# The short token pair goes first instead of last in a fused attention and two-layer MLP kernel

**Profiler page.** The page is one execution under the profiler, slowest core; times in us unless marked ns, Lnnn a source line. Parts: engine busy times, 40 slices in busy tenths (PEclk is TensorE's granted clock), DMA queues, the critical chain, the costliest instruction groups (busy, mean ns, idle before and its releaser), DMA issues.

```text
span 1095.2 us, 13878 instructions
## 1 busy us (share of the span) xinstructions
PE 1083.5 (99%) x4888; PEld 901.3 (82%) x4888; DVE 820.9 (75%) x1251; ACT 577.9 (53%) x995; POOL 147.1 (13%) x166
## 2 busy tenths in 40 slices
PE   9999999999999999999999999999999999999998
PEld 8978777778887888887888887888888788898897
DVE  6898888886678776667887667877667877766876
ACT  8887655545554445454444455444555444545443
POOL 6341214410001110001110000110000111000000
PEclk9999999999999999999999999999999999999999
DMA  8724632454233334233333423332422333432430
GB/s 319 277 90 156 241 120 94 166 202 140 101 106 135 135 104 137 101 125 115 113 123 101 139 101 121 120 135 102 139 101 102 135 135 108 143 104 89 151 119 34
DMA packets 30437, 144.55 MB, mean 132 GB/s; under 512 B 3232, under 2 KB 4256, under 8 KB 30368
## 3 DMA queue, kind: packets, MB, share of 16 engines
q1 hardware_dynamic: 30368, 143.67, 37.9%
HBM read 119.14 MB, written 24.51 MB: 131 GB/s over the span
## 4 chain that ended last, share of the span: by engine, by line
PE 88%; DVE 5%; ACT 4%; issue 2%; DMA 0%; POOL 0%; DVEq 0%; SPq 0%; ACTq 0%; POOLq 0%
PE ps L1119 29%; PE ps L1123 28%; PE ps L1120 28%; PE ps L1147 2%; DVE u L872 1%; DVE ring L942 1%; ACT gp L597 1%; ACT blocks L603 1%; DVE u L866 1%; DVE blocks L878 1%; ACT ring L659 1%; PE ps L1143 0%; DVE second L919 0%; PE ps L1144 0%; PE ps L1142 0%
## 5 line engine op out<-in xcount | busy, mean ns | idle before, releaser
L1119 PE MATMUL ps<-yx,ring 128*128 128x512 f32 (+1 forms) x504 | 198.4, 394 | 4.9 <-DVE ring L942 2.4
L1123 PE MATMUL ps<-yx,ring 128*128 128x512 f32 (+1 forms) x504 | 194.6, 386 | 0.7 <-DVE yx L857 0.7
L1120 PE MATMUL ps<-yx,ring 128*128 128x512 f32 (+1 forms) x504 | 194.3, 386 | 0.0
L907 DVE TENSOR_TENSOR gp<-blocks,gp 128x512 fp32r<-128x512 f32 (+1 forms) x192 | 130.4, 680 | 73.9 <-ACT blocks L603 72.5
L621 ACT ACTIVATE gp<-second 128x512 fp32r<-128x512 f32 (+1 forms) x144 | 89.1, 623 | 134.4 <-DVE second L919 132.1
L597 ACT ACTIVATE gp<-blocks 128x512 fp32r<-128x512 f32 (+1 forms) x144 | 89.1, 619 | 131.7 <-DVE blocks L878 114.9
L1123 PE MATMUL ps<-gp,wo_hi 128*128 128x512 f32 (+1 forms) x384 | 148.0, 385 | 0.6 <-DVE gp L907 0.6
L1120 PE MATMUL ps<-gp,wo_lo 128*128 128x512 f32 (+1 forms) x384 | 147.9, 385 | 0.0
L1119 PE MATMUL ps<-gp,wo_hi 128*128 128x512 f32 (+1 forms) x384 | 147.9, 385 | 0.0
L866 DVE TENSOR_TENSOR u<-ps,s 128x512 f32<-128x512 f32 (+1 forms) x120 | 81.4, 678 | 87.0 <-PE ps L1123 73.1
L1119 PE MATMUL ps<-vx,ring 128*128 128x512 f32 (+1 forms) x336 | 130.7, 389 | 0.2 <-ACT blocks L603 0.2
(11 more groups left out here) (130 smaller groups left out, 1734.2 us busy)
## 6 DMA issues: line engine op xcount, KB each, us to landing
ring<-weight_slots SPq DMA_DIRECT2D x100, 896.0 KB, 4.5
weight_slots<-ring SPq DMA_DIRECT2D x20, 896.0 KB, 5.0
kq<-in_kq_dram SPq DMA_DIRECT2D x23, 512.0 KB, 5.1
v_raw<-in_v_dram SPq DMA_DIRECT2D x10, 512.0 KB, 4.8
out_dram<-second SPq DMA_DIRECT2D x5, 1024.0 KB, 8.8
piece<-in_w_out_dram SPq DMA_DIRECT2D x14, 256.0 KB, 3.3
w_in_raw<-in_w_in_dram SPq DMA_DIRECT2D x2, 1024.0 KB, 11.3
raw_gate<-in_w_gv_dram SPq DMA_DIRECT2D x6, 256.0 KB, 6.0
```

What stands on the lines that cost most here:

```text
L907: nc.vector.tensor_tensor(g_block(group, b, 1), block_tile(group, b), g_block(group, b, 0).bitcast(F32), ALU.subtract).then_inc(g_split, 1)
L1119: nc.tensor.matmul(acc, w_h, x_h, start=start, stop=False, skip_group_check=more)
L1120: nc.tensor.matmul(acc, w_l, x_h, start=False, stop=False, skip_group_check=more)
L1123: return nc.tensor.matmul(acc, w_h, x_l, start=False, stop=stop, skip_group_check=more)
```

**Starting point.**

| what | before |
|---|---|
| time, median of 3 runs (lowest to highest) | 1097.62 us (1097.15 to 1098.2) |
| the profiled execution: its own time; its span | 1096.97 us; 1095.2 us |
| granted TensorE clock in all 40 slices | 9 tenths or more |
| busy share of TensorE, VectorE, ScalarE, GpSimd | 99%, 75%, 53%, 13% |
| VectorE busy tenths, slices 1 to 9 | 6 8 9 8 8 8 8 6 6 |
| chain that ended last: TensorE, VectorE, ScalarE, issue | 88%, 5%, 4%, 2% |
| matmuls in all | 4888 |

**Computes.**

```python
qn = q / (norm(q, axis=1) + 1e-6); kn = k / (norm(k, axis=1) + 1e-6)
a = softmax(kn.T @ qn / tau)                # 256 x 256
x = (v @ a).reshape(6016, 256)
h = x @ w_in;  x = maximum(0.01 * h, h) @ w_out
gate = 1 / (1 + exp(-(x @ w_gate)));  val = x @ w_val
out = (gate * val) @ w_out2
```

**Modification.** The list of half sizes is turned round, so that the pair with 448 columns per half is the first one, and the pairs of 512 follow. The place of a pair in `v` and `out` is now the sum of the sizes ahead of it.

```diff
-    HALVES = [HALF_MAX] * (PAIRS - 1) + [(N - 2 * HALF_MAX * (PAIRS - 1)) // 2]
+    HALVES = [(N - 2 * HALF_MAX * (PAIRS - 1)) // 2] + [HALF_MAX] * (PAIRS - 1)
     LAST = PAIRS - 1
...
-    assert 2 * sum(HALVES) == N and 0 < HALVES[-1] <= HALF_MAX
+    assert 2 * sum(HALVES) == N and 0 < HALVES[0] <= HALF_MAX
...
     def columns(x, p):
-        at = 2 * HALF_MAX * p
+        at = 2 * sum(HALVES[:p])
         return x[:, at:at + 2 * HALVES[p]].rearrange("(c p) n -> p c n", p=P)
```

**Forecast.** The prediction took TensorE, busy 99% of the span, to bound the kernel; its terms 0.6 + 0.5 + 0.4 - 0.3 summed to +1.2 us, giving 1098.8 us, no change within 0.2%, with a range of 1095.8 to 1102.6.

**Effect.** The kernel now needs 0.6% more time.

With the short pair first the kernel takes 1104.16 us (median of 6 runs, 1103.84 to 1105.44) against 1097.53 us (6 runs on the same chip, 1096.34 to 1098.2): a ratio of 1.006, 95% interval 1.005 to 1.0071, some 6.6 us more. The profiled execution took 1105.07 us, with a span of 1103.3 us against 1095.2.

A forecast was written before the change was run, and what follows sets the result against it.

The forecast's parts named there:

- the hidden steps: First pair's hidden groups: no loss of their own in the sum, so taken to shrink with TensorE's work.
- four gate and value steps: First pair: VectorE's sums, products and slot low part set the end; each loses about 0.15 us, together 0.6 us.
- the turn between hidden and gate groups: First pair's step from hidden to gate groups, with its fixed weight work: may lose 0.5 us.
- the end: End of the kernel, now at 512 columns: three VectorE operations and a transfer grow, about 0.4 us together.
- the head: Start of the kernel, VectorE at nine tenths: smaller splits gain some 0.3 us.
- the way to a slower end: VectorE's fixed splits bind whole first pair; twelve steps lose 0.4 us each, about 1103 us; slower by over 0.2%: chance 0.35.
- The work moved: TensorE work of 756 matmuls per pair: first pair loses 18.4 us, last gains 18.4, if both are TensorE-bound.

**Why the prediction was wrong.**

The prediction said 1098.8 us, no change within 0.2%, with a range up to 1102.6; measured were 1104.16 us, slower by 0.5 to 0.7%.

**The main cause.** The first pair also prepares the weights for all pairs, on GpSimd, ScalarE and VectorE, and this work does not depend on the token columns. With 448 columns TensorE's share of a step shrinks and the preparation does not, so the first pair gave back 10.1 us in the trace, where the last pair and the end of the kernel cost 18.35 (16.8 to its last group's first sum, 1.55 behind it). Two results show it. With that preparation nearly left out (from the fifth weight slot and the second piece of each output weight on), the kernel takes 1090.82 us with the short pair first and 1090.80 us with it last: the difference is gone. And with the preparation whole but the short pair second, the kernel takes 1097.24 us against 1096.95 before, and the second pair gives back 17.8 us.

**The step that failed first: the sum had no term for the hidden steps.** It counted four gate and value steps, the turn between hidden and gate groups, the end and the head, and took the first pair's hidden steps to shrink with TensorE's work. But after the change the hidden groups from the third to the seventh came 9.7 to 10.4 us apart, where TensorE's 45 matmuls take 9.12. There 3.67 us were lost in the trace. With the pieces of the output weights split over a sixteenth of their width, the kernel took 1100.33 us: 3.4 us over the kernel before run beside it, where the change alone had cost 6.6. The prediction did name this mechanism, but only as the way to a slower end, outside its sum: fixed slot and weight splits on VectorE bind the first pair, twelve steps lose 0.4 us each, about 1103 us. In the hidden steps that is what happened. The rows to read it from were there. The page before has VectorE at eight tenths or more in every slice of the first pair (the table of the profile before gives six tenths for slices 8 and 9; the page has eight). And in three hidden groups of the kernel before VectorE was busy for 26.3 us of 30.7, of which 6 us were nine piece splits and 3.3 us three slot splits, none with token columns (stretch and length, then busy us and count of TensorE, its weight loads, VectorE, ScalarE, GpSimd, then clock, DMA share, GB/s):

```profile
90.47:121.17 30.70, 30.70 (x137) 25.45 (x136) 26.29 (x41) 22.00 (x39) 5.40 (x13) 1.00 0.42 138
```

The busy time alone would not have told. With the columns' share taken off it is about 24.5 us, an estimate from the lengths at 512 and 448 columns, and TensorE needs 27.4. What fills the rest is VectorE's waiting. In the same three groups of the kernel after, 30.4 us long with VectorE busy for 26.1, its trace has no wait of VectorE for TensorE, but 3.3 us of waits for ScalarE and 1 us of short gaps of 0.1 us each.

**The step that failed next: the gate and value steps were mis-sized, 3.6 us instead of 0.6.** The prediction took VectorE's sums, products and the slot's low part for the binding chain and scaled them. That estimate gives steps of about 14.4 us; measured were 15.3. It left out GpSimd's four sums for a slot. In the kernel before they ended in time; now a chain through them, ScalarE's slot part, ScalarE's 512-column split for the next pair and its copy sets the next group, and the sums also lie beside VectorE's low parts and lengthen them. With these sums over 16 of 128 columns the step took 14.15 us, near the prediction's figure, and the kernel 1100.1 us, 2.9 us over the kernel before.

The two runs give 3.2 and 3.7 us back, together more than the whole 6.6, and the turn's share is in neither, so the shares cannot simply be added. Each may also take away work that the kernel before was paying for: nearly all the preparation left out with the short pair last saved 6.1 us. Only the comparison of the two orders with the preparation left out is free of that.

**Collisions made it worse.** VectorE and GpSimd slowed each other. In the kernel before GpSimd's slot sums in a hidden step fell beside VectorE's sums (L866 and the two behind it), which read one operand from PSUM; in the kernel after VectorE was late, and they fell beside the piece splits, which read two from SBUF. The timeline of both engines, first the kernel before, then after:

```profile
109.73 0.68 DVE L937 TENSOR_TENSOR wo_lo<-piece,wo_hi 128x512 fp32r<-128x512 f32 x1
110.33 0.69 DVE L937 TENSOR_TENSOR w_lo<-piece,w_hi 128x512 fp32r<-128x512 f32 x1
110.93 0.68 DVE L866 TENSOR_TENSOR u<-ps,s 128x512 f32<-128x512 f32 x1
...
110.88 0.47 POOL L485 TENSOR_TENSOR raw_gate<-raw_gate 128x128 f32<-128x128 f32 x1 [8.35 <-PE ps L1123]
111.30 0.46 POOL L486 TENSOR_TENSOR raw_gate<-raw_gate 128x128 f32<-128x128 f32 x1
```

```profile
106.25 0.95 DVE L937 TENSOR_TENSOR wo_lo<-piece,wo_hi 128x512 fp32r<-128x512 f32 x1
107.13 0.95 DVE L937 TENSOR_TENSOR w_lo<-piece,w_hi 128x512 fp32r<-128x512 f32 x1
...
105.81 0.85 POOL L485 TENSOR_TENSOR raw_gate<-raw_gate 128x128 f32<-128x128 f32 x1 [6.56 <-PE ps L1123]
106.61 0.92 POOL L486 TENSOR_TENSOR raw_gate<-raw_gate 128x128 f32<-128x128 f32 x1
```

The same split takes 0.95 us instead of 0.68, the same sum 0.85 to 0.92 instead of 0.46. The Trainium skill, "SBUF — State Buffer", section "Who interferes with whom", says that a VectorE instruction with two SBUF inputs contends with a GpSimd instruction that reads SBUF; this trace agrees. No run took the collisions away alone: narrowing a piece or a sum takes away both them and plain work. But two traces let them be counted, as the run with GpSimd's sums narrow in the gate steps has the same work as the kernel after in these three hidden steps, and met fewer of them there:

| hidden step, first sum to first sum | kernel after: us, lengthened VectorE instructions | narrow sums in the gate steps: us, lengthened |
|---|---|---|
| fourth to fifth | 9.84, 1 | 9.57, 0 |
| fifth to sixth | 10.11, 2 | 9.84, 1 |
| sixth to seventh | 10.40, 3 | 10.11, 2 |

Each lengthened instruction adds 0.27 to 0.29 us to its step, and the one step without any took 9.57 us. So of the 3.0 us by which these three steps of the kernel after exceed TensorE's 27.4, about 1.6 are collisions and 1.4 are the plain fixed work, by this count. That 0.45 us a step is close to the 0.4 us that the prediction had named for its slower end.

**What held.** TensorE's matmuls moved as reckoned: with the preparation nearly left out a hidden group of the first pair took 10.20 us at 512 columns and 9.12 at 448, which is 0.227 and 0.203 us for each of 45. The work moved was put at 18.4 us, though 756 matmuls at the prediction's own rates give 18.1 with the rounded and 18.7 with the unrounded ones; the last pair and the end cost 18.35. The longer end was put at 0.4 us; with the short pair second, which has the same end, the kernel took 0.3 us more than before, with an interval that holds zero. The turn from hidden to gate groups was put at 0.5 us and lost 0.9. The head was to gain 0.3 us, and the first group's first sum came 0.28 us earlier; but it came 0.45 us later with the short pair second, whose head is that of the kernel before, so a gain of this size is not shown.

**What to carry to other kernels.**

Ask of each place in a loop which engine's work there scales with the tile and which does not. A short tile belongs where everything scales with it; in the iteration that also does one-time preparation it frees the bounding engine and nothing else, while the others keep their fixed work. A rate that TensorE still keeps does not show that the others keep up: compare with what the bounding engine's time will be after the change, for each of them, its busy time per group plus the waits for other engines that stand between its own instructions. Here VectorE's busy time alone would have fitted, and with its waits it did not.

**What the runs showed of the hardware.**

TensorE's granted clock fell in some executions, and in the profiled run of the kernel after it fell in the first pair. There TensorE stood still for 0.76 us, worked for some 1.6 us, and stood still for 2.04 us; windows of 1 us (stretch and length, then busy us and count of TensorE, its weight loads, VectorE, ScalarE, GpSimd, then the granted clock, DMA share, GB/s):

```profile
119.00:120.00 1.00, 0.24 (x2) 0.20 (x2) 0.79 (x3) 0.00 (x0) 0.00 (x0) 1.00 0.89 308
...
122.00:123.00 1.00, 0.00 (x0) 0.00 (x0) 0.79 (x2) 1.00 (x3) 0.00 (x0) 0.74 1.02 404
123.00:124.00 1.00, 0.54 (x2) 0.53 (x3) 1.00 (x2) 0.32 (x1) 0.00 (x0) 0.50 1.05 444
...
129.00:130.00 1.00, 1.00 (x6) 0.91 (x5) 0.12 (x1) 0.79 (x2) 0.92 (x3) 0.84 0.97 409
130.00:131.00 1.00, 1.00 (x7) 0.91 (x6) 0.63 (x1) 1.00 (x2) 0.18 (x1) 1.00 0.20 79
```

From 2.4 GHz it went to 1.2 and came back after some 7 us, and matmuls of 448 columns came 0.37 us apart instead of 0.20 in between. That took about 2.7 us of TensorE's time in this execution, an estimate from 15 matmuls at either spacing. Yet it cost little of the measured time: two of the six runs kept a mean clock of 1.000 and took 1103.9 and 1104.3 us, the other four, at 0.996 to 0.998, 1103.8 to 1105.4. A likely reason, which no run tested, is that VectorE was behind in any case and caught up meanwhile. Elsewhere runs with a lower mean clock were longer. Where the gate steps had been made shorter by narrow sums, three runs at 1.000 took 1099.9 to 1100.1 us, and two at 0.998 and 0.996 took 1101.9 and 1102.0. With the short pair second, nine runs at 1.000 took 1096.5 to 1098.1 us, and one at 0.998 took 1100.2. Of these three no trace was kept, so where in the kernel their clock fell is not known.
